# VectorE's program: the two branches of the attention joined amid the first MoE instead of at the end

### What is the reference?

```python
def _attn_ref(q, k, v, n_global, n_local):
    scores = scale * np.matmul(q, k.transpose(0, 1, 3, 2))
    is_global = pos[None, :] < int(n_global)
    is_local = (rel >= 0) & (rel < int(n_local))
    ...
    scores = np.where(is_global | is_local, scores + bias, -1000000000.0)
    return softmax(scores) @ v

def _moe_ref(x, phi, w1, w2):
    logits = x @ phi
    slot_input = softmax_over_tokens(logits).T @ x
    for e in range(E):
        h = np.maximum(slot_input[e] @ w1[e], 0.0)
        slot_out[e] = h @ w2[e]
    return softmax_over_slots(logits) @ slot_out

def _moe2_ref(x, w_gate, w1, w2):
    logits = x @ w_gate
    expert_idx = np.argmax(logits, axis=1)
    for e in range(E):
        mask = expert_idx == e
        out[mask] = gate_w[mask, None] * (np.maximum(x[mask] @ w1[e], 0.0) @ w2[e])
```

### Which lines change?

VectorE's part of the soft MoE is cut in two: `soft_dve` ends behind group 0 and `C4`, and the new `late_dve` holds group 1 and the copy of `STR`. The `If`/`Else` of VectorE's program closes after `soft_dve`; `late_dve` and `route_dve` stand once, behind it, instead of once in each branch. `rectify` is what the loop over the groups held. TensorE's program is untouched.

```diff
--- before.py
+++ after.py
@@ -126,10 +126,10 @@
         attended = sem("attended")
         attend_pe, attend_dve = attention(nc, ctx, sb, psum, sem, block, attended, mem, ext, X, shared, ident, ones, Rsel, phi_sb, wg_sb, load_piece,
                   sp_passed, const_ready, rsel_ready, small_loaded, q_d, k_d, v_d, n_d, phi_d, wg_d)
-        soft_pe, soft_dve = soft_moe(nc, ctx, sb, psum, sem, block, attended, mem, ext, xmem, X, ident, ones, Rsel, phi_sb, load_piece,
+        soft_pe, soft_dve, late_dve = soft_moe(nc, ctx, sb, psum, sem, block, attended, mem, ext, xmem, X, ident, ones, Rsel, phi_sb, load_piece,
                  slot_loaded, rsel_ready, small_loaded, STR, Cn, CT, c_stored, st_out, ct_out, counting, r_iota, lt_done, c_dram)
         xst.close()
-        top1_moe(nc, ctx, sb, psum, sem, block, attend_pe, attend_dve, soft_pe, soft_dve, sp_passed, ident, ones, Rsel, wg_sb, mem, STR, CT, counting,
+        top1_moe(nc, ctx, sb, psum, sem, block, attend_pe, attend_dve, soft_pe, soft_dve, late_dve, sp_passed, ident, ones, Rsel, wg_sb, mem, STR, CT, counting,
                  c_stored, st_out, ct_out, r_iota, lt_done, v1_d, v2_d, c_dram, out_d)
         both.close()
 
@@ -1213,30 +1213,39 @@
         v.tensor_tensor(Cn[:], Cn[:], cr[:].unsqueeze(2).to_broadcast([P, TT, SLOTS]),
                         ALU.mult).then_inc(c_done, 1)
         dve.wait_ge(hsz_zeroed, 1)
-        for grp in range(EG):
-            for half in range(2):
-                dve.wait_ge(ht_done, 2 * grp + half + 1)
-                for r in range(REP):
-                    e = grp * REP + r
-                    ins = v.tensor_scalar(hsz[:, e, half * 4:half * 4 + 4, e * SPE:(e + 1) * SPE],
-                                          HTp[half].rearrange("p (c n) -> p c n", n=P)[
-                                              :, :, r * SLOTS + e * SPE:r * SLOTS + (e + 1) * SPE],
-                                          0.0, None, ALU.max)
-                ins.then_inc(relu_done, 1)
-            if grp == 0:
-                dve.wait_ge(c_rounded, 1)
-                for r in range(2):
-                    v.tensor_copy(C4[:, :, 2 * r, :], Chi.bitcast(F32))
-                    ins = v.tensor_tensor(C4[:, :, 2 * r + 1, :], Cn[:], Chi.bitcast(F32), ALU.subtract)
-                ins.then_inc(c4_done, 1)
+        rectify(dve, 0)
+        dve.wait_ge(c_rounded, 1)
+        for r in range(2):
+            v.tensor_copy(C4[:, :, 2 * r, :], Chi.bitcast(F32))
+            ins = v.tensor_tensor(C4[:, :, 2 * r + 1, :], Cn[:], Chi.bitcast(F32), ALU.subtract)
+        ins.then_inc(c4_done, 1)
+
+    def rectify(dve, grp):
+
+        v = nc.vector
+        for half in range(2):
+            dve.wait_ge(ht_done, 2 * grp + half + 1)
+            for r in range(REP):
+                e = grp * REP + r
+                ins = v.tensor_scalar(hsz[:, e, half * 4:half * 4 + 4, e * SPE:(e + 1) * SPE],
+                                      HTp[half].rearrange("p (c n) -> p c n", n=P)[
+                                          :, :, r * SLOTS + e * SPE:r * SLOTS + (e + 1) * SPE],
+                                      0.0, None, ALU.max)
+            ins.then_inc(relu_done, 1)
+
+    def late_dve(dve):
+
+        v = nc.vector
+        for grp in range(1, EG):
+            rectify(dve, grp)
         dve.wait_ge(st_done, 1)
         v.tensor_copy(STR[:].rearrange("p c r s -> p (c r s)"), STp).then_inc(st_out, 1)
 
     st.close()
-    return soft_pe, soft_dve
-
-
-def top1_moe(nc, ctx, sb, psum, sem, block, attend_pe, attend_dve, soft_pe, soft_dve, sp_passed, ident, ones, Rsel, wg_sb, mem, STR, CT, counting,
+    return soft_pe, soft_dve, late_dve
+
+
+def top1_moe(nc, ctx, sb, psum, sem, block, attend_pe, attend_dve, soft_pe, soft_dve, late_dve, sp_passed, ident, ones, Rsel, wg_sb, mem, STR, CT, counting,
              c_stored, st_out, ct_out, r_iota, lt_done, v1_d, v2_d, c_dram, out_d):
 
 
@@ -2044,11 +2053,11 @@
         with dve.If(fast > 0):
             usual()
             soft_dve(dve)
-            route_dve(dve)
         with dve.Else():
             general()
             soft_dve(dve)
-            route_dve(dve)
+        late_dve(dve)
+        route_dve(dve)
 
     st.close()
```

### Where does the old version spend its time?

The page is one execution under the profiler, slowest core; times in us unless marked ns, Lnnn a source line. Parts: engine busy times, 40 slices in busy tenths (PEclk is TensorE's granted clock), DMA queues, the critical chain, the costliest instruction groups (busy, mean ns, idle before and its releaser), DMA issues.

```text
span 435.7 us, 9356 instructions
## 1 busy us (share of the span) xinstructions
PE 420.3 (96%) x3024; PEld 351.4 (81%) x3025; DVE 237.0 (54%) x789; ACT 210.1 (48%) x416; POOL 207.4 (48%) x213
## 2 busy tenths in 40 slices
PE   8999999999999999998979998999999999999995
PEld 6899999999999998653325967688888888888884
DVE  6667767777776776556200778583333332333333
ACT  3888778778888864322010025382333333333233
POOL 5999999999999920010001021244333334444320
PEclk9999999999999999999998999999999999999999
DMA  7856989899976279479996479411111111111110
GB/s 223 298 222 256 408 339 418 328 348 358 358 252 244 90 263 387 169 244 372 386 388 208 110 285 345 162 56 60 60 54 46 50 60 60 60 57 40 55 53 6
DMA packets 29110, 89.08 MB, mean 204 GB/s; under 512 B 3408, under 2 KB 5968, under 8 KB 29072
## 3 DMA queue, kind: packets, MB, share of 16 engines
q1 hardware_dynamic: 25456, 78.47, 48.6%
q0 software_dynamic: 3296, 9.70, 7.0%
q10 hardware_dynamic: 320, 0.42, 0.4%
HBM read 80.72 MB, written 8.13 MB: 204 GB/s over the span
## 4 chain that ended last, share of the span: by engine, by line
PE 73%; DMA 10%; POOL 7%; DVE 4%; issue 2%; ACT 2%; SPq 0%; DVEq 0%; POOLq 0%; ACTq 0%
PE O L466 12%; PE Yq L1637 11%; PE Yq L1638 10%; PE Yq L1639 10%; PE PT L448 6%; DMA ext<-in_moe_w 5%; POOL kl L401 4%; PE S L439 3%; PE S L438 3%; POOL qs L397 3%; PE Gp L1568 3%; PE XTp L914 3%; DMA w2h<-in_moe_w 2%; PE Lp L1003 2%; DMA k_raw<-in_k 2%
## 5 line engine op out<-in xcount | busy, mean ns | idle before, releaser
L543 ACT ACTIVATE shared<-shared,nm 128x256 f32<-128x256 f32 (+1 forms) x192 | 83.7, 484 | 29.8 <-DVE nm L656 29.5
L466 PE MATMUL O<-V,PTs 128*128 128x65 f32 x704 | 90.1, 269 | 0.3 <-ACT PTs L579 0.3
L466 PEld LDWEIGHTS O<-V,PTs 128*128 128x128 f32 x704 | 86.5, 191 | 1.5 <-issue 1.0
L656 DVE CUSTOM_DVE_ANT_0 shared<-S,TA 128x256 f32<-128x256 f32 (+1 forms) x192 | 68.7, 396 | 34.4 <-PE S L439 32.3
L1637 PE MATMUL Yq<-w2h,hh 128*128 x208 | 83.0, 399 | 0.4 <-issue 0.4
L1638 PE MATMUL Yq<-w2l,hh 128*128 x208 | 81.2, 390 | 0.0
L1639 PE MATMUL Yq<-w2h,hl 128*128 x208 | 81.1, 390 | 0.0
L401 POOL TENSOR_TENSOR kl<-k_raw,kh 128x816 fp32r<-128x816 f32 x30 | 58.0, 1932 | 4.7 <-ACT kh L558 2.7
L1939 DVE SCALAR_TENSOR_TENSOR hl<-Gp,hh 128x512 fp32r<-128x512 f32 x56 | 38.1, 688 | 39.8 <-ACT hh L1749 35.7
L397 POOL TENSOR_TENSOR qs<-q_raw,qs 64x768 fp32r<-64x768 f32 x30 | 54.7, 1824 | 2.4
L448 PE MATMUL PT<-ident,shared 128*128 128x128 f32 x352 | 54.9, 275 | 0.5 <-ACT shared L543 0.5
(11 more groups left out here) (246 smaller groups left out, 562.5 us busy)
## 6 DMA issues: line engine op xcount, KB each, us to landing
mem<-in_moe_w SPq DMA_DIRECT2D x9, 2048.0 KB, 10.8
ext<-in_moe_w SPq DMA_DIRECT2D x6, 2048.0 KB, 15.4
V<-in_v SPq DMA_DIRECT2D x16, 715.0 KB, 6.4
k_raw<-in_k SPq DMA_DIRECT2D x13, 816.0 KB, 6.4
q_raw<-in_q SPq DMA_DIRECT2D x13, 768.0 KB, 4.4
xmem<-in_moe_w SPq DMA_DIRECT2D x2, 2048.0 KB, 8.5
w2h<-in_moe_w SPq DMA_DIRECT2D x1, 2048.0 KB
w2l<-in_moe_w SPq DMA_DIRECT2D x1, 2048.0 KB, 15.8
```

The costliest lines, as they stand in the source:

```text
L466: mm = pe.matmul(O[grp % 2][:, at:at + VC], PTs[:, par, (h * kbs + kb) * P:(h * kbs + kb + 1) * P], V[buf][:, h, vb, :], start=(n == 0), s ...
L543: nc.scalar.activation(Pb[:, par, h, 0:width(g)], Pb[:, par, h, 0:width(g)], ACT.Exp, bias=nm[:, par, h:h + 1], scale=-1.0).then_inc(exp_d ...
L656: v.tensor_tensor_reduce(Pb[:, par, h, 0:w], S[par][h][:, 0:w], tab, -SCALE, HUGE, ALU.add, ALU.min, nm[:, par, h:h + 1]).then_inc(biased, 1)
```

### How fast was the old version?

| what | value |
|---|---|
| median of 3 runs | 438.51 us (438.42 to 438.53) |
| span of the profiled execution | 435.7 us |
| TensorE busy | 420.3 us (96%) |
| VectorE busy | 237.0 us (54%), 789 instructions |
| chain that ended last | PE 73%, DMA 10%, POOL 7%, DVE 4% |
| mean granted TensorE clock | 0.995 |
| soft MoE's group 0 / group 1 in the trace | about 199 to 214 us / 214 to 237 us |
| routing of the top-1 MoE | about 239 to 256 us |

### What was expected?

The prediction took the first MoE to be bound by its weights, with 20.34 us of waits on the last weight block. Its sum was 0 removed, 0 added, 438.51 us again; it predicted 438.5 us, between 437.7 and 439.6 us.

### What happened to the run time?

Change in run time: -0.39%.

The kernel after takes 436.59 us (median of 5, 436.52 to 437.29), the kernel before in the same comparison 438.42 us: a ratio of 0.9961, 95% interval 0.9945 to 0.9978. It is faster by about 1.8 us. In a later comparison on another chip the same kernel gave 0.9960 (0.9945 to 0.9975). The span of the profiled execution went from 435.7 to 434.7 us.

The account below looks back on a forecast made before the run.

Parts of the forecast that it names:

- 12.57 us of idle time there: At VectorE's jump in the first MoE: VectorE idles for TensorE's transposes, so a code fetch may take 12.57 us unnoticed.
- 2.85 us more on TensorE: Beyond VectorE's idle time in the first MoE: TensorE, idle at 229.00 us for a weight block, has 2.85 us more.
- 0 removed: On the path that runs: the change removes no tensor operation, so this term of the sum is 0.
- The row of 22 packets: Code fetched while the kernel runs: 22 packets and 0.36 MB, so the jump may stop VectorE for an unpriced time.
- The strongest argument against: Routing between the MoEs or the fetch at the join: VectorE stops about 2 us, giving 440.5 us; slower had chance 0.17.
- the 15.4 us there: At the join in the first MoE: VectorE's and TensorE's idle time together, about 15.4 us, available to hide the fetch.
- The range: Whole kernel: 437.7 to 439.6 us around 438.5 us, with chance 0.72 of a time within 0.2%.

### Why was the prediction wrong?

**The main cause.** The change made the kernel 1.8 us faster (ratio 0.9961, 0.9945 to 0.9978) because VectorE's program no longer ends with a far jump. Before, the branch that ran had to jump at its end over the whole other branch; a packet of code moved about 1 us after VectorE's last operation, and no engine had an operation left to hide that (the last in the timeline is VectorE's, to 432.41 us). (That the engine waited for this code is read from the packet and from the distance of the jump; no row shows the wait itself.) From VectorE's last operation to the end of the execution (the tail) the kernel before needed 3.3 us and the kernel after 1.1 us: 2.2 us less. With a jump over 600 never executed memsets put back at the end of the kernel after, the tail was 3.2 us and the time 438.97 us, 1.0007 of the kernel before; with a jump over 8 the tail stayed at 1.1 us. With VectorE's Else branch left out of the kernel before and nothing else changed, the tail was 1.1 us and the time 0.9944 of the kernel before. With a jump over 600 memsets added to that kernel at 209 us instead of at the end, the tail stayed at 1.1 us: in these runs the place of the jump makes the tail, and not the length of the program.

**The step that failed: the price of the place the jump left.** The prediction saw that the jump moves from the end of the program to 209 us, and priced only the new place: 12.57 us of idle time there, then 2.85 us more on TensorE. For the old place it put "0 removed", without looking at what follows the last operation: that term was 2.2 us. The trace of the kernel before had the row: VectorE's last operation starts at 431.73 us, takes 0.68 us, and the span ends at 435.7 us, with a packet of code between 433.5 and 434 us. Amid the first MoE VectorE waited for TensorE anyway, 12.57 us with the jump and without it; at the end of the engine that finishes last nothing else ran that could hide it. The chain of waits ends at the last tensor operation, so its shares did not show these 3.3 us. That the end of the program was a place to price as well the runs show: a tail of 3.2 to 3.3 us behind a far jump, of 1.1 us behind none, and of 1.1 us behind the near one too.

**What held: VectorE has time for the fetch at the join.** The prediction gave the fetch 12.57 us before anything moves. Two code packets of queue q14 now move at about 209.6 and 214.9 us, the second over 6 us before VectorE's next operation at 221.70 us, and VectorE's idle time there is 12.57 us in both traces. The jump delayed no VectorE operation at the join. The row of 22 packets that the prediction read as the code traffic did not answer to VectorE's jumps, though: that queue, q8, kept its 22 packets when VectorE's Else branch was left out and fell to 20 when TensorE's was. VectorE's far jumps go with packets of q14: two in 209 to 222 us with the jump there, two behind the last operation with it at the end, none in either place without.

**What was missed at the join: the weights.** The prediction asked only whether the fetch would delay VectorE, not whether it would delay the transfers it runs among, with the DMA engines at a mean share of 1.03. Eight executions were profiled. All six with a far jump of VectorE at 209 us have TensorE begin on the second last weight piece at 229.76 to 230.27 us, the two without at 228.56 and 229.00 us; adding only that jump to a kernel without any moved it from 228.56 to 229.97 us. The rows of SyncE, which issues the transfers, show the delay as it arises: from about 208 us on, its issues of the last two pieces take 9.67 and 9.73 us together in the two without the jump, and 10.61 to 10.89 us in the six with it. So about 1 us of lateness goes with the jump; the other 0.4 us of the step from 228.56 to 229.97 us was there before the jump, since these issues began at 207.85 us in the one kernel and at 208.27 us in the other. That the two fetches do it is argued from their place, and how two packets of about 8 KB come to cost so much was not settled.

In total time the join's cost is less sure: 0.9966 (0.9949 to 0.9983) with the jump against 0.9944 (0.9931 to 0.9956) without, on two chips, with intervals that overlap slightly. The point estimates say about 0.2%, 1 us. The profiled executions give a second estimate: the kernel before and a second execution of the kernel after, on two chips but both with their lower granted clock (0.90) in 222 to 239 us, start VectorE's last operation at 431.73 and 432.29 us, 0.56 us apart. The 2.2 us of the tail less 0.6 to 1 us would leave 1.2 to 1.6 us, and 1.8 us were measured, with 0.7 us as the half width of the interval (0.17%). The share of the join stays an estimate.

**The clock scatters by as much.** TensorE's granted clock falls to 0.50 in some stretch of a few us in seven of the eight profiled executions, and not always in the same one. In the kernel before it lies in 222 to 239 us (0.90 on average, 0.50 from 230 to 233 us), where the chain is on the last weight transfer until 234.59 us; in the profiled kernel after it lies in 256 to 275 us (0.91 on average, 0.50 from 266 to 269 us), where matmuls of 0.39 us take 0.63 us, on the chain that ended last. In another execution of the kernel after it lay in 222 to 239 us again (0.90), and VectorE's last operation then started at 432.29 instead of 432.91 us. So the same kernel has it in either place. Four of the six executions with the jump at 209 us had it in 256 to 275 us and neither of the two without; whether the later pieces make that more likely is not shown.

**The strongest argument against did not occur.** It was a stop of VectorE in the routing between the MoEs because code lies elsewhere, or a fetch at the join that outlasts the 15.4 us there. (Its price, about 2 us, was likened to TensorE's wait of 2.85 us, which is longer.) VectorE starts `own_rows` at 239.28 us before and 239.67 us after, and takes the first sorted indices at 255.51 and 255.91 us: 16.2 us in both, busy for 12.83 us in both; and the second packet at the join moved at 214.9 us, ahead of VectorE's next operation at 221.70 us. Nor does TensorE's own far jump now set the end: with TensorE's Else branch left out of the kernel after, the tail remained 1.1 us and the ratio was 0.9969, no better than 0.9961.

**The range.** It reached down to 437.7 us because the change was taken to remove nothing; with the 2.2 us of the tail in the sum it would have been centred near 436.3 us, and 436.59 us inside.

### What carries over to other kernels?

When a jump or a branch moves, price the place that it leaves as well as the one that it goes to, and read the time between an engine's last operation and the end of the span: in this kernel nothing hid a far jump there, and it cost 2.2 us. Put the join of two long branches where its engine waits anyway (here that gained 1.8 us), or let the branch that usually runs stand last so that it falls through to the end (this form was not tried here); if the wait is one for weights, look also at whether the pieces still land on time. In this kernel only the engine that finishes last paid: TensorE's last matmul ends 1.6 us before VectorE's last operation, and leaving out TensorE's far jump gained nothing (0.9969 against 0.9961).

### What did the runs show of the hardware?

- With a far jump at the end of VectorE's program, over the whole other branch (the kernel before) or over 600 memsets (the far jump put back), the tail was 3.3 and 3.2 us. In the other six executions it was 1.1 us, in that with a jump over 8 memsets too. The difference was 2.1 to 2.2 us.
- The profile lists two queues of the kind `instruction`: q8 with 22 packets and 0.36 MB in the kernel after, about 16 KB each, and q14 with 17 packets and 0.14 MB, about 8 KB each. Without TensorE's Else branch q8 had 20 and q14 still 17; without VectorE's, in the kernel before, q8 had its 22 and q14 fell from 16 to 15. From 209 to 222 us q14 had two packets in all six executions with VectorE's far jump at 209 us and none in the other two. Between VectorE's last operation and the end of the span it had one packet in the two executions with the far jump at the end and none in the other six.
- With VectorE's far jump at 209 us, where VectorE was idle for 12.54 to 12.57 us with it and without, TensorE started on the second last weight piece of 2 MB 0.8 us later (229.76 against 229.00 us, after against before) and 1.4 us later (229.97 against 228.56 us, the jump alone added), at a mean share of the DMA engines of 1.03 from 205 to 222 us. About 1 us of it shows in SyncE's issues of the last two pieces (9.7 us in the two executions without the jump, 10.6 to 10.9 us in the six with it), and TensorE began on the second last piece 11.0 us after they ended, with and without it. How the jump does so stays open.
